# Reciprocal-sum transposes moved next to the queries' transposes, and a new order of two copies on ScalarE, in a windowed attention

**Trace summary.** One profiled execution on the slowest core, in us unless ns is written; L12 is line 12 of the kernel. 1 busy time (PEld: TensorE's weight loads), 2 busy tenths in 40 slices (PEclk: granted clock), 3 DMA queues, 4 the chain that ended last, 5 costly groups with the idle time before them and its releaser, 6 DMA issues.

```text
span 598.0 us, 10696 instructions
## 1 busy us (share of the span) xinstructions
PE 583.3 (98%) x3319; PEld 489.4 (82%) x3320; DVE 331.0 (55%) x846; ACT 187.7 (31%) x435; POOL 121.7 (20%) x187
## 2 busy tenths in 40 slices
PE   7999999999999999999999999999999999999995
PEld 4777777889889989899988999888887788777784
DVE  5877788787644465444554467674222279722211
ACT  4888888342010000100001004131221378521121
POOL 4444443998000000000000000001121112221120
PEclk9999999999999999999999999988999999999999
DMA  7966542463010000100001008014511169311110
GB/s 151 208 136 100 128 127 71 128 191 106 0 54 0 1 1 1 53 0 0 0 0 54 1 1 281 18 54 147 223 39 48 35 182 335 118 52 37 35 48 20
DMA packets 74544, 47.63 MB, mean 80 GB/s; under 512 B 52751, under 2 KB 60943, under 8 KB 74512
## 3 DMA queue, kind: packets, MB, share of 16 engines
q1 hardware_dynamic: 70288, 39.50, 23.9%
q0 software_dynamic: 2480, 7.34, 3.8%
q10 hardware_dynamic: 1744, 0.39, 0.3%
HBM read 40.93 MB, written 7.08 MB: 80 GB/s over the span
## 4 chain that ended last, share of the span: by engine, by line
PE 88%; DVE 4%; issue 3%; DMA 2%; ACT 2%; DVEq 0%; ACTq 0%; POOL 0%; POOLq 0%
PE wide L1240 12%; PE bank L1240 11%; PE wide L1242 11%; PE wide L1241 11%; PE bank L1242 11%; PE bank L1241 11%; PE wide L1228 9%; PE bank L1485 4%; PE wide L1465 3%; PE wide L1338 2%; DMA xg<-x_scratch,src_i 1%; ACT p_sc L515 1%; DMA out<-yrow,dst_i 1%; DVE h_act L863 1%; PE wide L1235 1%
## 5 line engine op out<-in xcount | busy, mean ns | idle before, releaser
L863 DVE TENSOR_SCALAR h_act<-bank,alpha_sb 128x384 f32<-128x384 f32 x62 | 38.3, 617 | 108.5 <-PE bank L1242 108.5
L1240 PE MATMUL bank<-x_hl,wts 128*128 (+1 forms) x248 | 85.3, 344 | 0.0
L1242 PE MATMUL bank<-x_hl,wts 128*128 (+1 forms) x248 | 83.6, 337 | 0.0
L1241 PE MATMUL bank<-x_hl,wts 128*128 (+1 forms) x248 | 83.3, 336 | 0.0
L1240 PE MATMUL wide<-wts,h_h 128*128 128x512 f32 x192 | 75.7, 394 | 2.3 <-DVE h_l L866 2.3
L1242 PE MATMUL wide<-wts,h_l 128*128 128x512 f32 x192 | 75.9, 395 | 0.0
L1241 PE MATMUL wide<-wts,h_h 128*128 128x512 f32 x192 | 75.7, 394 | 0.0
L1122 DVE TENSOR_TENSOR hg_l<-wide,hg_h 128x256 fp32r<-128x256 f32 (+1 forms) x45 | 21.7, 511 | 61.3 <-ACT hg_h L603 61.0
L1240 PE MATMUL wide<-wts,hg_h 128*128 (+1 forms) x120 | 51.8, 432 | 0.1
L1240 PE MATMUL bank<-wts,xg_h 128*128 (+1 forms) x120 | 50.2, 418 | 0.3 <-DVE xg_l L1115 0.3
L1240 PEld LDWEIGHTS bank<-x_hl,wts 128*128 128x128 f32 x248 | 46.7, 188 | 1.7
(11 more groups left out here) (211 smaller groups left out, 1029.2 us busy)
## 6 DMA issues: line engine op xcount, KB each, us to landing
stage<-in_moe_w SPq DMA_DIRECT2D x32, 512.0 KB, 7.2
ring<-in_moe_w_in SPq DMA_DIRECT2D x16, 256.0 KB, 3.1
ring<-in_moe_w_out SPq DMA_DIRECT2D x16, 256.0 KB, 2.9
v_raw<-in_v SPq DMA_DIRECT2D x16, 192.0 KB, 2.8
x_scratch<-x2row SPq DMA_DIRECT2D x4, 768.0 KB, 4.3
k_raw<-in_k SPq DMA_DIRECT2D x14, 192.0 KB, 3.4
q_raw<-in_q SPq DMA_DIRECT2D x14, 192.0 KB, 3.9
v_win<-in_v SPq DMA_DIRECT2D x16, 96.0 KB, 2.6
```

Of the source, the lines that this page charges most:

```text
L863: link(ts(h, acc, 0.0, alpha_sb[:, j:j + 1], ALU.min, ALU.mult))
L1240: pe.matmul(acc, lhs[0], rhs[0], start=start, stop=False)
L1241: pe.matmul(acc, lhs[0], rhs[1], start=False, stop=False)
L1242: return pe.matmul(acc, lhs[1], rhs[0], start=False, stop=stop)
```

**Timings so far.**

| what | value |
|---|---|
| time, median of 3 runs | 599.62 us (599.44 to 599.68) |
| the profiled execution | 599.86 us, span 598.0 us |
| TensorE busy over the span | 583.3 us (98%) |
| VectorE, ScalarE busy over the span | 331.0 us (55%), 187.7 us (31%) |
| stretch 61.16 to 72.81 us, one pair of 11.65 us | PE 11.39, DVE 8.93, ACT 9.81, POOL 5.06 us busy; granted TensorE clock 1.00 |
| one exponential of 128x256 on ScalarE | 0.51 us, and 0.19 us to read its sum, partly overlapped |

**Task.**

```python
scores = scale * np.matmul(q, k.transpose(0, 1, 3, 2))
...
scores = np.where(keep, scores + bias, -1000000000.0)
scores = scores - np.max(scores, axis=-1, keepdims=True)
a = np.exp(scores)
a = a / (np.sum(a, axis=-1, keepdims=True) + 1e-09)
return np.matmul(a, v).astype(np.float32)
```

**Patch.** Of a pair's three pairs of reciprocal transposes, those of the third block of the pair before (done in the first part) and those of the first block (done in the second part) now stand at the end of TensorE's part, behind the transposes of keys and queries, ahead of the next scores. Those of the second block stay where they were, between scores and value products. In the last pair nothing is moved on TensorE, but the last block's are put ahead of a piece of the next layer. On ScalarE, in the third part, both turned halves are copied before the exponentials; in the other parts the second half's copy stays behind the first head's exponentials.

```diff
@@ ScalarE
                             evacuate(b - 1, (u - 1) % BLOCKS, 1 - bp, 0)
+                            if u == 2:
+                                evacuate(b - 1, 1, 1 - bp, 1)
                         for i in range(2):
                             act.wait_ge(m_ready, 2 * b + i + 1)
-                            if i and (not first or u):
+                            if i and u < 2 and (not first or u):
                                 evacuate(b - 1, (u - 1) % BLOCKS, 1 - bp, 1)
@@ TensorE
-                def values(b, u, bp, par):
+                def reciprocals(b, u, bp):
+
                     pe.wait_ge(att_done, b + 1)
                     pe.wait_ge(rs_ready, b + 1)
                     for a, t in enumerate(TILES(u)):
                         pe.transpose(OB[bp][:, WIN + t % 2 * P:WIN + t % 2 * P + P],
                                      r_row[:, bp, a].rearrange("p i d -> p (i d)"), ident[:])
+
+                def values(b, u, bp, par, turned=False):
+                    if not turned:
+                        reciprocals(b, u, bp)
@@
-                            values(b - 2, 0, bp, par)
+                            values(b - 2, 0, bp, par, turned=not last)
                         elif not first:
-                            values(b - 2, u + 1, bp, 1 - par)
+                            values(b - 2, u + 1, bp, 1 - par, turned=u == 1 and not last)
@@ if not last:
                                 turn_in(3 * n + 3 + k_, qk_tiles(1 - par)[4 * k_:4 * k_ + 4], (par + 1 + k_) % 2)
+                            if u == 1 or not u and not first:
+                                reciprocals(b - 1, (u - 1) % BLOCKS, 1 - bp)
@@ behind the pairs
                 turn_p(END - 1, BLOCKS - 1, (END - 1) % 2)
+                reciprocals(END - 1, BLOCKS - 1, (END - 1) % 2)
                 up_ahead(1, range(DC // 2))
-                values(END - 1, BLOCKS - 1, (END - 1) % 2, 1)
+                values(END - 1, BLOCKS - 1, (END - 1) % 2, 1, turned=True)
```

**Forecast.** TensorE was taken to bound the attention. 2.3 us from the wait and 2.1 us from shape switches make 4.4 us at best; less about 0.8 us, the forecast was 596.0 us, range 594.9 to 598.4 us.

**Effect.** Run time went down by 0.65%.

The changed kernel took 595.86 us (median of 7 runs, 594.34 to 597.49) against 599.62 us for the kernel before (7 runs beside it, 598.07 to 600.34): a ratio of 0.9935, 95% interval 0.992 to 0.9949. Its profiled execution took 594.69 us with a span of 592.8 us.

The account below looks back on a forecast made before the run.

Parts of the forecast that it names:

- The wait: First part of each pair: value products wait for ScalarE's second turned half; reordering saves 0.33 us per pair, 2.3 us.
- where it had put 0.5: First part of a pair: the reordered copy leaves the value products about 0.5 us to spare.
- Its count: Attention: the 0.33 us wait goes in seven pairs, 2.3 us together.
- The switch of shape: TensorE in attention: leaving the scores' shape costs 0.15 us; two switches fewer per pair, 0.30 us in seven pairs, 2.1 us.
- The deduction of 0.8 us: Attention loop: about 0.8 us off, as ScalarE's third-part exponentials and the reciprocals needed before the next scores are tight.
- a sum of 4.4 us: Attention: best-case gain, 2.3 us from the wait and 2.1 us from the shape switches.
- the prediction's strongest way to a slower kernel: Every pair: late ScalarE or reciprocal row holds up scores, some 0.3 us per pair longer, 601.5 us; chance of slower 0.04.
- The prediction's step that nothing behind the attention gives the gain back: Behind the attention: work starts from its results and TensorE is full, so the remaining gain moves the end.

**Why the prediction was right.**

**The main cause.** The kernel became 3.8 us faster because TensorE, which is busy all through the attention, needs 11.01 us for a pair of heads instead of 11.65. Two things make it up: a wait for ScalarE that is gone, and matmuls that change their shape less often. With ScalarE's copy alone moved ahead of the exponentials, a pair took 11.32 us: the wait of 0.33 us in front of the value products was gone. With the reciprocal transposes alone moved, a pair took 11.35 us: 0.15 us for each of two places. Both together give 11.65 - 0.33 - 0.30 = 11.02. Over the attention the traces show 3.32 us: 3.18 in the third to the seventh pair, 0.25 in the second and 0.48 in the last, less 0.59 in the first. The rest of the 3.8 us lies within the interval of the medians.

**The wait.** The prediction read it from two distances in the timeline, 0.70 us between reciprocal transposes and value products in the first part of a pair and 0.37 us in the second, and took it that the reordered copy would end in time. That was right: the distance became 0.37 us, and the copies now end 0.69 us ahead of the value products, where it had put 0.5. Its count was one too high. It said seven pairs; the second pair had no such wait before (it took 11.31 us then, not 11.65, and the copy had ended at 19.43 us, ahead of the products' 19.59), so that there are five pairs of 0.33 us, and the last with 0.44 us: 2.10 us with the copies alone reordered, not 2.3.

**The switch of shape.** The prediction took 0.15 us for it from two transposes that cost 0.37 us behind the scores and 0.21 us inside a row of transposes. That held in the pairs, as said above. It also held where the transposes were put behind the value products, far from the keys' transposes: 0.13 and 0.16 us less in the two parts in which nothing else waited. And at the end of the attention, where the transposes moved from one place behind full 128*128 matmuls to another, nothing was gained: 18.92 us against 18.93 us with the transposes alone moved. All three fit a cost of going from 64*128 (scores), 128*64 (value products) and 128*128 (transposes) to one another. The Trainium skill, TensorEngine Tiling (Array Packing), section Key Properties, says that a change of the tiling mode drains TensorE. By that rule fewer changes are faster, and the trace agrees in direction; the page gives no time, and the 0.15 us is this kernel's. In the changed kernel's trace the time shows at the weight loads: they are idle for 0.17 us ahead of the first value products (64.45 us) and of the scores (67.15 us), and not at all ahead of the reciprocal transposes that follow the keys' (66.73 us). What inside the engine takes the time isn't shown by these runs.

**The deduction of 0.8 us.** From a sum of 4.4 us the prediction took off 0.8, for exponentials of ScalarE and a reciprocal row that might come late in the loop. Here the reasons were mostly wrong, and that the size was near is luck. Nothing comes late in a pair of the steady loop: it is as short as the plain sum, and the waits for exponentials were 1.2 us in seven places before, the same with the copies alone reordered, and 1.4 us in eight in the changed kernel. By the traces 1.1 us are missing from the 4.4: 0.2 at the wait (2.10 us instead of 2.3), some 0.3 at the switches (with the transposes alone moved 1.17 us, and 0.59 lost in the first pair, so 1.76 instead of 2.1), and the 0.59 us in the first pair. There the queries' transposes are done before VectorE has made the reciprocal row, and transposes ahead of the scores hold the scores for 0.95 us more. With only that one place put back the first pair took 9.68 us instead of 10.28, and the whole stretch to the MLP's second layer 0.56 us less. A late row was the prediction's strongest way to a slower kernel; it is real, but in one pair of eight.

**To the end.** The stretch from the first scores to the MLP's second layer became 3.32 us shorter, and the medians 3.8 us, the interval of the ratio being 3.1 to 4.8 us of 599.62. The prediction's step that nothing behind the attention gives the gain back holds. In the traces of two single runs the spans differ by 5.2 us; some 1.5 of the 2 us more are one stretch of reduced clock near 394 us that the profiled run of before had and the other had not.

**What to carry to other kernels.**

Where TensorE is full, its instructions' order has a price of its own, in this kernel 0.15 us for a change of the matmuls' shape: count the places where the shape of the matmuls changes, and put work of one shape together. Before moving something ahead of the matmuls that feed the other engines, look in every turn of the pipeline, the first above all, whether its input is there. An operation that another engine needs next goes ahead of one that has slack, and the two distances in the timeline, with the wait and without it, say in advance what that is worth.

**What the runs showed of the hardware.**

In the kernel before, the granted clock fell to its lower level near 394 us while TensorE was busy without a gap (10.00 of the 10 us from 390 on), behind matmuls with few columns. In the changed kernel's trace the same matmuls were followed by no fall, so these runs don't show what decides it. The chain of waits of the kernel before and of the changed one, each from the last matmuls for the logits of the experts' gate on (start us, us, what; the matmuls of L1240 to L1242, in the changed kernel L1242 to L1244, have 512 columns):

```profile
392.75 1.73 PE wide L1338 x16
394.49 0.45 PE bank L1240
394.94 0.43 PE bank L1241
```

```profile
389.58 1.74 PE wide L1340 x16
391.32 0.33 PE bank L1242
391.65 0.23 PE bank L1243
```

After the same 16 matmuls of 8 columns, the first run went on with 0.43 us for one matmul and the second with 0.23 us. The Trainium skill, TensorE: Matmul & The Clock Gate, part 1, gives 426.7 ns and 215.7 ns from start to start at the two levels of the clock, 1.2 and 2.4 GHz, for 512 columns of bf16. The matmuls here are of another type (the profile says f32); the 0.43 us agrees with the first figure, and the 0.23 us lies 0.01 us above the second. Of the six kernels' traces three show a fall at this place (before, with the copies alone reordered, and with the first pair as before) and three don't. As far as the mean clocks tell, it also differs between runs of one kernel and makes up much of their spread: of the 20 runs of the kernel before, the nine at 0.996 took 597.91 to 599.42 us and the five at 0.990 to 0.992 took 600.42 to 601.27 us.
